# Silu in one ScalarE step, a reordered first tail, low parts of four weight pieces on TensorE, and g applied to x

## The edit

- ScalarE applies Silu to the gate bank and frees it; VectorE's multiply by the gate goes.
- The factor g goes from the weights (gate and value) to x, in the steps that split x into hi and lo.
- In the first duo of tile 0, the low parts of weight pieces 0 to 3 are formed by TensorE as ident·src − ident·hi in PSUM and copied by ScalarE. VectorE forms those of pieces 4 to 6 after the two additions of y. Pieces 7 to 9 are loaded at the start of the second duo.
- In that duo's tail both attended products come first, the second into another bank, then both transposes of k; the two normalisations follow each other; GpSimd's products r·k and ·u come between the levels; x is transposed and split before the second duo's steps, the state's update is moved behind that, in part into the second duo's first slot.

```diff
+        minus_ident = h_hi[:, 0, 0:P]
+        lo_banks = [ps_acc[:, 0:2, :].rearrange("p c t -> p (c t)")[:, 0:PIECE],
+                    ps_gv[:, :, :].rearrange("p c t -> p (c t)")[:, 0:PIECE]]
-        EARLY_SLOTS = [3, 5, 7, 9, 11, 13, 14]
+        HI_SLOTS = [3, 4, 5, 8, 10, 12, 13]
+        LO_SLOTS = [5, 7, 9, 11]
...
-        def run_tile_0(duo_steps, first_duo_slot, begin, part, end):
+        def run_tile_0(duo_steps, first_duo_slot, begin, late, part, end):
             def second_duo_slot(i):
-                if i == 0:
-                    begin(0)
                 part(0, 2 * i)
                 part(0, 2 * i + 1)
+                if i == 0:
+                    late(0)
             duo_steps(0, 0, first_duo_slot)
+            begin(0)
             duo_steps(0, 1, second_duo_slot)
             end(0)
...
# TensorE
+                if first_duo(a, duo):
+                    attended(a, duo, 0)
+                    attended(a, duo, 1)
+                    k_token_major(a, duo, 0)
+                    k_token_major(a, duo, 1)
+                    return
...
+            def begin(n):
+                x_transposed(n)
+                state_update(0, 0, 0)
+            def late(n):
+                state_update(0, 0, 1)
+            def weight_rest(n):
+                hi, _, _ = pieces[n]
+                bank, src = lo_banks[n % 2], stage[stage1_of[n]]
...
+                pe.wait_ge(wt_hi, n + 1)
+                blocks = [slice(c, c + P) for c in range(0, PIECE, P)]
+                for cols in blocks:
+                    mm(bank[:, cols], ident[:, :], src[:, cols], start=(cols.start % TOK == 0), stop=False)
+                for cols in blocks:
+                    last = mm(bank[:, cols], minus_ident, hi[:, cols], start=False,
+                              stop=(cols.stop % TOK == 0 or cols.stop == PIECE))
+                last.then_inc(lo_full, 1)
+            def weights_early(i):
+                if i in LO_SLOTS:
+                    weight_rest(LO_SLOTS.index(i))
...
# ScalarE
+            def weight_lo(n):
+                act.wait_ge(lo_full, n + 1)
+                nc.scalar.activation(pieces[n][1], lo_banks[n % 2], ACT.Copy).then_inc(wt_lo, 1)
+                load_piece(n + len(stage))
...
-                    nc.scalar.activation(act_h[:, f % 2, toks], ps_gate[:, toks], ACT.Sigmoid).then_inc(sig_done, 1)
+                    nc.scalar.activation(act_h[:, f % 2, toks], ps_gate[:, toks], ACT.Silu).then_inc(gate_used, 1)
...
-                    nc.scalar.activation(x_hi[:, c, toks], bank[:, toks], ACT.Copy).then_inc(x_hi_done, 1)
+                    nc.scalar.activation(x_hi[:, c, toks], bank[:, toks], ACT.Copy, scale=gcol[:, c:c + 1]
+                                         ).then_inc(x_hi_done, 1)
...
+                if first_duo(a, duo):
+                    squares(a, duo, 0)
+                    squares(a, duo, 1)
+                    normalise(a, duo, 0)
+                    normalise(a, duo, 1)
+                    k_back(a, duo, 0)
+                    return
...
+            def begin(n):
+                x_split_hi(n)
+                k_back(0, 0, 1)
+                for later in range(EARLY, EARLY + len(stage)):
+                    load_piece(later)
...
# VectorE
-                    after(dve, sig_done, n, FC, f + 1)
-                    tt(hidden, hidden, ps_gate[:, toks], ALU.mult).then_inc(gate_used, 1)
...
-                    tt(x_lo[:, c, toks], bank[:, toks], x_hi[:, c, toks].bitcast(F32), ALU.subtract
-                       ).then_inc(x_lo_done, 1)
+                    nc.vector.scalar_tensor_tensor(out=x_lo[:, c, toks], in0=bank[:, toks], scalar=gcol[:, c:c + 1],
+                                                   in1=x_hi[:, c, toks].bitcast(F32), op0=ALU.mult,
+                                                   op1=ALU.subtract).then_inc(x_lo_done, 1)
...
+                if first_duo(a, duo):
+                    own_term(a, duo, 0)
+                    own_term(a, duo, 1)
+                    add_y(a, duo, 0)
+                    add_y(a, duo, 1)
+                    for n in range(len(LO_SLOTS), EARLY):
+                        weight_piece(n)
+                    return
...
# GpSimd
+                    if first_duo(a, duo):
+                        if level in (2, 4):
+                            r_times_k(a, duo, level // 2 - 1)
+                        elif level in (3, 5):
+                            times_u(a, duo, level // 2 - 1)
```

More of the change, by code:

```diff
@@ L133, in rwkv_moe_kernel @@
         phase2.close()
-        ps_gate = psum("ps_gate", [P, TOK])
-        ps_val = psum("ps_val", [P, TOK])
+        ps_gv = psum("ps_gv", [P, 2, TOK])
+        ps_gate = ps_gv[:, 0, :]
+        ps_val = ps_gv[:, 1, :]
         ps_acc = psum("ps_acc", [P, KC, TOK])
@@ L149, in rwkv_moe_kernel @@
         a_zeroed = sem("a_zeroed")
+        minus_ident_done = sem("minus_ident_done")
+        lo_full = sem("lo_full")
         mask_step = sem("mask_step")
@@ L189, in rwkv_moe_kernel @@
         val_full = sem("val_full")
-        sig_done = sem("sig_done")
         gate_used = sem("gate_used")
@@ L285, in rwkv_moe_kernel @@
             cols = slice(first * P, first * P + PIECE)
-            pieces += [(wt[0][:, c, cols], wt[1][:, c, cols], src[c * P:(c + 1) * P, cols], c)
+            pieces += [(wt[0][:, c, cols], wt[1][:, c, cols], src[c * P:(c + 1) * P, cols])
                        for wt, src in ((wg, g_w1), (wv, v_w1)) for c in range(KC)]
@@ L291, in rwkv_moe_kernel @@
                                wo[1][:, c:c + OPC, :].rearrange("p a n -> p (a n)"),
-                               o_w1[c * P:(c + OPC) * P, :].rearrange("(a p) n -> p a n", p=P), None))
+                               o_w1[c * P:(c + OPC) * P, :].rearrange("(a p) n -> p a n", p=P)))
                 needed["out", c] = len(pieces)
-        EARLY_SLOTS = [3, 5, 7, 9, 11, 13, 14]
-        EARLY = len(EARLY_SLOTS)
+        HI_SLOTS = [3, 4, 5, 8, 10, 12, 13]
+        LO_SLOTS = [5, 7, 9, 11]
+        EARLY = len(HI_SLOTS)
         x1s2 = x1s[:, :, :].rearrange("p a n -> p (a n)")
@@ L342, in nothing, with first_duo @@
             pass
-        def run_tile_0(duo_steps, first_duo_slot, begin, part, end):
+        def run_tile_0(duo_steps, first_duo_slot, begin, late, part, end):
             def second_duo_slot(i):
-                if i == 0:
-                    begin(0)
                 part(0, 2 * i)
                 part(0, 2 * i + 1)
+                if i == 0:
+                    late(0)
             duo_steps(0, 0, first_duo_slot)
+            begin(0)
             duo_steps(0, 1, second_duo_slot)
             end(0)
+        def first_duo(a, duo):
+            return first_tile(a) and duo == 0
         def run_tile(a, duo_steps, part, end):
@@ L414, in load_duo @@
                 load_k_prev(batches[0], a, waits[batches[0]][2])
-                for b in batches:
+                for b in batches if first_tile(a) else ():
                     after(sp, y_full, waits[b][1])
                     load_r(b, a)
+                for b in batches:
+                    if not first_tile(a):
+                        after(sp, y_full, waits[b][1])
+                        load_r(b, a)
                     after(sp, v_used if last_tile(a) and b // 2 else u_taken, waits[b][1])
@@ L515, in attended @@
                 b = 2 * duo + j
-                after(pe, y_taken, a, B, b)
+                y = ps_acc[:, 2, :] if first_duo(a, duo) and j else ps_desk
+                after(pe, y_taken, a, B, 0 if first_duo(a, duo) else b)
                 if isinstance(a, int) and a == 0:
@@ L533, in attended @@
                         hd = 2 * q + o
-                        last = mm(ps_desk[:, hd * D:(hd + 1) * D], A[:, j, q, o, :], vL[j][:, hd, :],
+                        last = mm(y[:, hd * D:(hd + 1) * D], A[:, j, q, o, :], vL[j][:, hd, :],
                                   start=(first_tile(a) and hd == 0), stop=(hd == H - 1))
@@ L563, in x_transposed @@
                     pe.wait_ge(y_taken, 2)
+                    pe.wait_ge(wt_lo, len(LO_SLOTS))
                 else:
@@ L631, in end @@
                 hidden_out(n, FC - 1)
-            run_tile_0(duo_steps, nothing, x_transposed, part, end)
+            def begin(n):
[6 more added lines that the diff above has]
+                bank, src = lo_banks[n % 2], stage[stage1_of[n]]
+                if n == 0:
+                    pe.wait_ge(minus_ident_done, 1)
+                if n >= 2:
+                    pe.wait_ge(wt_lo, n - 1)
+                pe.wait_ge(wt_hi, n + 1)
[9 more added lines that the diff above has]
+                    weight_rest(LO_SLOTS.index(i))
+            run_tile_0(duo_steps, weights_early, begin, late, part, end)
             run_tile(1, duo_steps, part, end)
@@ L691, in load_piece, with weight_hi, weight_piece @@
                 act.dma_start(staged(stage[i], src), src).then_inc(st_in[i], 16)
-            def weight_piece(n):
```

(67 more changed lines are left out.)

## The computation

```python
# attention: B=4, H=8, S=768, D=48; per batch and head, over time t
y[t]  = r[t] @ (state + (u * k[t])^T v[t])
state = w[t][:, None] * state + k[t]^T v[t]
# x: y as 3072 tokens of 384 channels
xn  = x / sqrt(mean(x*x) + 1e-6) * rms_g
g   = xn @ w_gate                      # 384 x 1536
x1  = (g * sigmoid(g) * (xn @ w_val)) @ w_out
h   = max(x1 @ w1, x1 @ w2, x1 @ w3)   # 384 x 768
out = h @ w_out2
```

## The kernel as it stood

| | |
|---|---|
| median of 3 runs | 1025.79 us (1025.1 to 1026.0) |
| profiled execution | 1024.53 us, span 1022.8 us |
| PE busy | 985.8 us, 96% |
| DVE busy | 608.5 us, 59% |
| ACT busy | 273.5 us, 27% |
| POOL busy | 395.4 us, 39% |
| mean granted TensorE clock | 0.988 |

### Its profile

One profiled execution on the slowest core, in us unless ns is written; L12 is line 12 of the kernel. 1 busy time (PEld: TensorE's weight loads), 2 busy tenths in 40 slices (PEclk: granted clock), 3 DMA queues, 4 the chain that ended last, 5 costly groups with the idle time before them and its releaser, 6 DMA issues.

```text
span 1022.8 us, 16311 instructions
## 1 busy us (share of the span) xinstructions
PE 985.8 (96%) x5680; PEld 869.4 (85%) x5680; DVE 608.5 (59%) x999; ACT 273.5 (27%) x536; POOL 395.4 (39%) x396
## 2 busy tenths in 40 slices
PE   4788999999999999999999999999999999999998
PEld 3678999888888888888888888888888888898988
DVE  8878699877787877687777768244331212121221
ACT  2333322413133222313132222333321212121211
POOL 5624475554554645355544555122121212111111
PEclk9699999999999999999999999999999999999999
DMA  6633221404030211213030400212201010101000
GB/s 204 181 84 107 79 79 47 125 1 144 12 103 22 99 54 60 63 46 107 0 112 12 133 22 5 93 47 77 93 1 62 10 53 15 46 23 38 23 8 31
DMA packets 36207, 64.52 MB, mean 63 GB/s; under 512 B 4928, under 2 KB 22720, under 8 KB 36160
## 3 DMA queue, kind: packets, MB, share of 16 engines
q1 hardware_dynamic: 30288, 52.12, 16.0%
q10 hardware_dynamic: 5872, 11.80, 3.9%
HBM read 54.46 MB, written 9.44 MB: 62 GB/s over the span
## 4 chain that ended last, share of the span: by engine, by line
PE 89%; DVE 6%; issue 2%; POOL 1%; ACT 1%; DMA 0%; SPq 0%; DVEq 0%; POOLq 0%; ACTq 0%
PE ps_sc L509 10%; PE ps_acc L490 8%; PE ps_acc L492 8%; PE ps_acc L491 8%; PE ps_gate L490 6%; PE ps_val L490 6%; PE ps_val L492 6%; PE ps_val L491 6%; PE ps_gate L492 6%; PE ps_gate L491 6%; PE ps_desk L534 4%; PE ps_sc L492 2%; PE ps_sc L490 2%; PE ps_sc L491 2%; PE ps_desk L529 2%
## 5 line engine op out<-in xcount | busy, mean ns | idle before, releaser
L1181 POOL TENSOR_TENSOR kT<-kT,wT 128x256 f32<-128x256 f32 x164 | 166.3, 1014 | 161.6 <-PE ps_sc L509 117.0
L509 PE MATMUL ps_sc<-rB,kT 128*96 128x128 f32 (+4 forms) x1152 | 156.2, 281 | 18.1 <-DVE rB L944 9.7
L509 PEld LDWEIGHTS ps_sc<-rB,kT 128*96 128x96 f32 (+4 forms) x1152 | 146.8, 182 | 30.2 <-DVE rB L944 17.3
L1154 POOL TENSOR_TENSOR h_lo<-act_h,h_hi 128x512 fp32r<-128x512 f32 (+1 forms) x83 | 102.1, 1230 | 115.2 <-ACT h_hi L714 112.3
L1249 POOL TENSOR_TENSOR h_lo<-h2f,h_hi 128x512 fp32r<-128x512 f32 x36 | 46.2, 1284 | 247.5 <-ACT h_hi L882 247.5
L944 DVE TENSOR_TENSOR rB<-rB,wT 128x512 f32<-128x512 f32 x144 | 118.0, 825 | 37.6 <-PE ps_sc L509 33.7
L490 PE MATMUL ps_gate<-x_hi,wg_hi 128*128 128x512 f32 (+1 forms) x252 | 96.9, 385 | 9.4 <-DVE act_h L913 7.4
L714 ACT ACTIVATE h_hi<-act_h 128x512 fp32r<-128x512 f32 (+1 forms) x84 | 48.0, 571 | 194.7 <-DVE act_h L916 194.5
L968 DVE COPY_PREDICATED A<-mask,ps_sc 126x512 f32<-126x512 uint8 (+4 forms) x120 | 99.9, 832 | 0.0
L490 PE MATMUL ps_acc<-h_hi,wo_hi 128*128 128x512 f32 (+1 forms) x252 | 95.8, 380 | 0.5 <-POOL h_lo L1154 0.3
L490 PE MATMUL ps_val<-x_hi,wv_hi 128*128 128x512 f32 (+1 forms) x252 | 95.8, 380 | 0.0
(11 more groups left out here) (135 smaller groups left out, 1967.3 us busy)
## 6 DMA issues: line engine op xcount, KB each, us to landing
kT<-in_k_channels SPq DMA_DIRECT2D x24, 256.0 KB, 3.6
wT<-in_w_channels SPq DMA_DIRECT2D x24, 256.0 KB, 4.0
rB<-in_r_channels SPq DMA_DIRECT2D x48, 128.0 KB, 2.7
kL<-in_k_tokens SPq DMA_DIRECT2D x24, 192.0 KB, 2.4
rL<-in_r_tokens SPq DMA_DIRECT2D x24, 192.0 KB, 2.5
vL<-in_v_tokens SPq DMA_DIRECT2D x24, 192.0 KB, 2.4
x_scratch<-x1s SPq DMA_DIRECT2D x6, 768.0 KB, 4.5
xn<-x_scratch SPq DMA_DIRECT2D x6, 768.0 KB, 4.3
```

The source lines that it names most:

```text
L509: last = mm(ps_sc[lefts, j, q * T:(q + 1) * T], kT[2 * duo + j][:, q, lefts], rights, start=True, stop=True)
L1154: tt(h_lo[:, f % 2, toks], act_h[:, f % 2, toks], h_hi[:, f % 2, toks].bitcast(F32), ALU.subtract).then_inc(h_lo_done, 1)
L1181: tt(half(kT[b][:, :, :], h, 0), half(kT[b][:, :, :], h, 0), block_decay(b, h, 1), ALU.mult).then_inc(k_scaled, 1)
```

## Expected

TensorE sets the time except in the first 200 us, where it waits for nearly full VectorE. Terms of 5.5, 5 and 1.5 us sum to 12 us: 1025.8 - 12 = about 1013.5 us, 8 in 10 between 1007 and 1019.5.

## On the chip

Run time went down by 0.75%.

| | before | full change |
|---|---|---|
| median | 1025.66 us (1025.1 to 1026.0, 4 runs) | 1017.39 us (1015.82 to 1019.09, 4 runs) |
| profiled execution, span | 1024.53 us, 1022.8 us | 1015.82 us, 1014.1 us |

The ratio is 0.9925, 95% interval 0.9914 to 0.9936: 0.75% faster, 6.6 to 8.8 us. The forecast was 1013.5 us, in a range of 1007 to 1019.5.

What follows compares the result with a forecast made beforehand.

Steps and rivals of the forecast that it cites:

- In the steady stretch Silu brings nothing: From 200 to 400 us: TensorE is busy 199.15 of 200 us, so removing Silu's multiplies from VectorE gains nothing.
- The first duo: First pair of batches: VectorE loses four low parts, the second attended product waits less; first gate matmul about 5.5 us earlier.
- The second duo: Beside the second pair of batches: TensorE waits 7.4 us for the gate multiply; removing twelve multiplies saves 5 us.
- The second tile: 120 to 200 us: TensorE idles some 3 us and VectorE again loses 5 us of work; gain 1.5 us.
- g on x: Where x is split: a scaled subtraction, named a small cost, with no size given.
- The feared side: First duo: 48 low-part matmuls, 11 us, delay the score chain; later terms return 7 us; about 1030 us. Slower: chance 0.04.
- The other small cost named: Loads of weight pieces 7 to 9 come later; a small cost with no size given.

## Afterwards

### Why the time fell by 8 us, and not by 12

**The cause.** Three parts of some 3 us each made the kernel faster: the reordered tail, Silu, and the four low parts formed on TensorE. All three act before the second tile, where VectorE and the chain through it held TensorE back; g on x takes a little back. In timed runs on one chip, with the kernel before at 1024.7 us, the parts were taken out singly and in pairs:

| kernel | ratio to before |
|---|---|
| reordered tail and g on x | 0.9980 |
| the same, and Silu | 0.9953 |
| the same, and low parts on TensorE | 0.9949 |
| all of it (another session) | 0.9925 |
| all of it, g left out | 0.9914 |

Silu is worth 2.5 to 2.8 us, the four low parts on TensorE 2.9 to 3.2 us (each beside and without the other), g on x costs 1.1 us, and the reordered tail, 2.0 us with g, is worth about 3.1. Each ratio is uncertain by 0.001 to 0.0015, so a part, which is the difference of two, by up to 2 us: that each of the three counts is shown, which is the largest is not. g's 1.1 us is within that noise; the trace, further below, shows it.

**"In the steady stretch Silu brings nothing" was right.** From 200 to 400 us VectorE lost 15 us of work, and TensorE was busy 199.15 us before and 199.90 after.

**The first duo, forecast 5.5 us.** The first gate matmul came 7.3 us earlier, at 45.12 instead of 52.41. Of this, 1.1 us is an earlier load (VectorE's second rescale of r began at 9.98 instead of 11.07), 0.15 us the seven levels (from that rescale to the last masked copy of scores, 22.65 us before and 22.5 after), and 6.05 us the tail (from there to the gate matmul, 18.7 us before and 12.6 after). The full change also issues the loads of r for both batches of the duo ahead of those of v, which the list of changes leaves out; but with the same loads and Sigmoid put back the rescale began at 11.10, so the 1.1 us may be luck. In two other profiles with the same first duo the matmul came at 47.19 and 47.49, so 5 to 6 us is fair and the size was right. The account of it was not. The prediction counted 4 us for VectorE's subtractions and the rest for the tail.
- The tail gained 4.3 us by its reorder: with the tail reordered and the low parts still on VectorE, 14.4 us passed from the last mask to the first gate matmul, against 18.7. Not all of it need be the order: the second attended product, which VectorE's addition of y waits for, ran at half clock before and took 3.65 us; in that run it ran at the full clock and took 1.95.
- In the same run the levels were 1.4 us longer, which the sum left out. The reorder put GpSimd's r·k and ·u between them, where VectorE is busy (its rows are in the last section).
- Taking the subtractions off VectorE paid in both places. Three of the four stand in the levels: they cost 2.4 us there, by the difference between 24.2 us (VectorE subtracting, TensorE's matmuls run as well) and 21.8 us (no engine doing the work). With the work on TensorE the levels took 22.5 to 23.7 us and TensorE was busy 10.00 of 10 us from 20 to 30 us: the limit moved from VectorE on to TensorE. The fourth stands behind the last mask: the tail took 14.3 and 14.4 us with it on VectorE and 12.6 to 13.5 us without.

**The clock.** The prediction's sum has no term for it. It rose: the second of the page's 40 slices, 26 to 51 us, went from 6 to 8 tenths, and from 20 to 30 us the granted clock went from 0.77 to 1.00, the level of 2.4 GHz, where TensorE was busy 7.06 of 10 us before and 10.00 after. In the levels this paid little: with VectorE still subtracting and TensorE's matmuls run for nothing, the clock was full from 20 to 30 us and the levels took 24.2 us, against 24.1 and 24.7 us without these matmuls. In the tail it counts. In that same run the clock stood at half there, and VectorE had to wait for the second attended product before it could add it:

```profile
40.93 3.61 PE L550 MATMUL ps_acc<-vL,A 128*128 128x48 f32 x16
...
44.65 0.55 DVE L1083 TENSOR_TENSOR xn<-xn,ps_acc 128x384 f32<-128x384 f32 x1 [2.04 <-PE ps_acc L550]
```

The same two steps in the full change, at the full clock:

```profile
35.97 1.95 PE L550 MATMUL ps_acc<-vL,A 128*128 128x48 f32 x16
...
39.00 0.55 DVE L1084 TENSOR_TENSOR xn<-xn,ps_acc 128x384 f32<-128x384 f32 x1
```

The tail took 16.1 us at half clock, and 14.3 us in the run with the same steps on VectorE and no low-part matmuls on TensorE, where the two products took 2.29 and 1.95 us instead of 3.65 and 3.61. The kernel's ratio with the matmuls run for nothing was 0.9942 (0.9927 to 0.9958), not to be told from 0.9953 nor from the full change's 0.9925. With the low parts formed by no engine, two executions with a mean granted clock of 0.997 took 1014.8 and 1014.9 us, and four with 0.990 to 0.993 took 1017.4 to 1019.7; all four of the full change stood at 0.996 to 0.998. So how much of the 8 us came by way of the clock in the tail stays open. The Trainium skill's page "Perfetto Trace Analysis" (Matmul Optimizations) says that the engine scales its power with its use and so wants matmuls back to back. The full change agrees, 1.00 where TensorE was busy without a gap; but with the low parts formed by no engine the clock was also 1.00 there, at 5.25 of 10 us busy. What the traces add is that a faster clock shortens little while another engine sets the pace.

**The second duo, forecast 5 us.** It was 3.2 us, 68.77 to 65.53 us, and with Sigmoid and the multiply put back it was 68.93 us: all of it is Silu's. All five profiles with Silu have 64.7 to 65.8 us there, the three with Sigmoid 68.2 to 68.9. The mechanism was right; the term was put at 5 us and measured 3.2. TensorE's 7.4 us of waits for the gate multiply became 1.7 us for the multiply by the value bank, but its waits in that stretch for the masked scores, another of VectorE's steps, rose from 0.7 to 2.3 us. A wait that is removed is an upper bound, and 5 us of an engine's work on a path that is mostly its own is one too.

**The second tile, forecast 1.5 us.** It was 0.7 us longer, and 0.3 longer with Sigmoid back: Silu brought nothing. This step was wrong. The prediction took VectorE's busy share, 19.25 of 20 us, and TensorE's 3 us idle for cause and effect. TensorE's waits from 120 to 200 us before were 2.3 us for GpSimd's rescaled k and 0.8 us for the masked scores, and none for the gate multiply; 1.8 us for GpSimd's k were left.

**g on x, called a small cost and left out of the sum.** It is paid in every pass. ScalarE's split of 128x512 takes 0.69 us with the factor and 0.60 without, VectorE's 0.74 and 0.68; the last low part ends 0.27 us too late for the first gate matmul, and a steady pass takes 113.14 us instead of 112.86. Without g it takes 112.88 to 112.89. From tile 2 on this is 1.3 us. The Trainium skill's page "ScalarE: Activation LUTs" (What ACT_TABLE_LOAD costs) gives about 93 ns for each per-partition operand of an ACTIVATE; the trace agrees, 0.69 - 0.60 = 0.09 us.

**The feared side.** TensorE's low-part matmuls, placed ahead of the scores, were priced at 0.23 us each, 11 us in all, if they delayed the chain. They ran in about 2 us for each piece, 8 us in all, and mostly filled time in which TensorE had been idle: the levels took 22.5 to 23.7 us with them and 21.8 us when no engine did that work. The rate of 0.23 us was read from a product that ran at a granted clock of 0.50; at 1.00 the trace has 72 matmuls, not 48, at some 0.11 us each. The other small cost named, the later loads of three weight pieces, shows in no wait of TensorE.

Summed over the profiles: 7.5 + 3.2 - 0.7 - 1.3 = 8.7 us, against 12 forecast. Of the 3.3 us missing, 2.2 are the second tile, 1.8 the second duo and 1.3 g, and the first duo gave 2.0 more than forecast.

**What stays open.** Why the levels of the first duo take 22.5 us in the full change and 23.5 and 23.7 us in the runs with Sigmoid back and with g left out, whose first duo has the same steps (most of the difference is in TensorE's first low part, 2.1 us against 2.9 and 3.1, at a granted clock of 1.00 in all three); how much the clock in the tail brought; and so how much of the full change's spread, 1015.8 to 1019.1 us against 1025.1 to 1026.0 before, comes from there. The 0.7 us that tile 1 gained in length was not traced to one cause. That GpSimd's earlier products lengthen the levels is argued from the trace; no run moved them alone. The stretches above come from one profile of each kernel, and those of the full change from the fastest of its four executions.

### What to carry to other kernels

Before you price work taken off a busy engine, find the row of waits by which it holds the limiting engine in that very stretch: VectorE at 96% of a window held TensorE for nothing that Silu removed. Price moved work on its new engine and on every pass that repeats it: a factor moved from weights, split once, to activations, split in each pass, costs 0.28 us in every steady pass. When several parts are changed together, measure the stretches between fixed marks of the trace; here that found the loss in the levels inside a gain in the tail. And read the granted clock beside a row before you take a rate from it: 16 matmuls took 3.65 us at half clock and 1.95 at full.

### What the runs showed of the hardware

VectorE's steps lengthen beside GpSimd's. Two rescales of r in the same level of the kernel after, equal in shape, on VectorE:

```profile
29.86 1.49 DVE L1011 TENSOR_TENSOR rB<-rB,wT 128x512 f32<-128x512 f32 x1
...
31.88 0.67 DVE L1011 TENSOR_TENSOR rB<-rB,wT 128x512 f32<-128x512 f32 x1
```

And on GpSimd beside them:

```profile
29.60 1.20 POOL L1250 TENSOR_TENSOR prod<-prod,ub 128x384 f32<-128x384 f32 x1
```

The first began while GpSimd multiplied by u, from 29.60 to 30.80, and took 1.49 us; the second, with GpSimd idle, 0.67. The first ended 31.35, 0.55 us after GpSimd's multiply, which is about what a step of 0.67 us needs. The Trainium skill's "GPSIMD Engine Reference" (Specifications) says that GpSimd's way into SBUF is shared with VectorE and contended by VectorE's instructions with two SBUF inputs; both steps read two, and the rows agree. In the run with VectorE's low parts and TensorE's matmuls kept, GpSimd had finished this multiply at 32.50 us, before the first of the two rescales began at 32.84, and that one took 0.68 us. So GpSimd's work is not free for VectorE when it is moved into VectorE's busy stretch.

The granted clock also differs between kernels that differ little: from 20 to 30 us it was 0.73 with the four low parts on VectorE and TensorE busy 6.15 us, and 1.00 with them formed by no engine and TensorE busy 5.25 us. I had expected it to fall in both.
